# Turning u with VectorE and HBM scratch, h issued up to four tiles early, and w_out left to two engines

**Profiler page.** The page is one execution under the profiler, slowest core; times in us unless marked ns, Lnnn a source line. Parts: engine busy times, 40 slices in busy tenths (PEclk is TensorE's granted clock), DMA queues, the critical chain, the costliest instruction groups (busy, mean ns, idle before and its releaser), DMA issues.

```text
span 372.6 us, 11118 instructions
## 1 busy us (share of the span) xinstructions
PE 307.8 (83%) x4588; PEld 226.2 (61%) x4588; DVE 179.7 (48%) x291; ACT 159.3 (43%) x269; POOL 92.9 (25%) x220
## 2 busy tenths in 40 slices
PE   1485769778888579997734999999999999999995
PEld 1364546556565332331312788888888888888884
DVE  0444335455462148200126665766757757657540
ACT  1223223444434322130066456556556565565551
POOL 3131111131310000000078332332422423324220
PEclk9997588999998988999685699999999999999999
DMA  7979877999996898999900010010010110100101
GB/s 313 360 251 357 302 246 264 337 367 381 419 366 204 328 396 296 429 429 411 394 11 0 0 59 29 28 56 28 28 56 28 47 38 28 56 28 28 56 30 57
DMA packets 14617, 70.23 MB, mean 188 GB/s; under 512 B 1536, under 2 KB 1664, under 8 KB 12928
## 3 DMA queue, kind: packets, MB, share of 16 engines
q1 hardware_dynamic: 14592, 69.87, 49.1%
HBM read 63.58 MB, written 6.29 MB: 188 GB/s over the span
## 4 chain that ended last, share of the span: by engine, by line
PE 60%; issue 29%; DMA 4%; POOL 2%; DVE 2%; ACT 2%; SPq 0%; POOLq 0%; ACTq 0%
PE psum L864 36%; PE psum L878 5%; PE psum L616 5%; PE psum L650 3%; PE psum L687 3%; PE psum L851 3%; PE psum L635 2%; DMA qk<-in_qk_dram 2%; DMA fixed<-in_fixed_dram 2%; POOL wraw L303 1%; PE psum L627 1%; PE psum L674 1%; POOL kW L292 1%; ACT e_sb L434 1%; DVE negmax L587 1%
## 5 line engine op out<-in xcount | busy, mean ns | idle before, releaser
L864 PE MATMUL psum<-Wh,utH 128*128 128x512 f32 x192 | 77.9, 406 | 0.8 <-DVE utL L578 0.8
L864 PE MATMUL psum<-Wl,utH 128*128 128x512 f32 x192 | 75.9, 395 | 0.0
L864 PE MATMUL psum<-Wh,utL 128*128 128x512 f32 x192 | 75.7, 394 | 0.0
L578 DVE TENSOR_TENSOR utL<-psum,utH 128x512 fp32r<-128x512 f32 x48 | 33.1, 691 | 56.8 <-ACT utH L443 56.8
L434 ACT ACTIVATE e_sb<-psum,negmax 128x1024 f32<-128x1024 f32 x24 | 26.8, 1117 | 37.8 <-DVE negmax L587 37.8
L864 PEld LDWEIGHTS psum<-Wh,utH 128*128 128x128 f32 x192 | 36.6, 191 | 8.3 <-DVE utL L578 1.5
L864 PEld LDWEIGHTS psum<-Wl,utH 128*128 128x128 f32 x192 | 36.6, 191 | 7.9
L292 POOL COPY kW<-qk 128x1344 f32<-128x1344 f32 x16 | 21.0, 1310 | 80.6 <-DMA qk<-in_qk_dram 80.6
L864 PEld LDWEIGHTS psum<-Wh,utL 128*128 128x128 f32 x192 | 36.7, 191 | 6.9
L616 PE MATMUL psum<-kW,qk 64*32 64x64 f32 x1536 | 22.9, 261 | 15.4 <-DMA fixed<-in_fixed_dram 7.8
L465 DVE TENSOR_REDUCE nmax<-psum 128x12 f32<-128x768 f32 x16 | 15.3, 957 | 37.7 <-PE psum L616 37.7
(11 more groups left out here) (110 smaller groups left out, 418.0 us busy)
## 6 DMA issues: line engine op xcount, KB each, us to landing
qk<-in_qk_dram SPq DMA_DIRECT2D x16, 784.0 KB, 7.3
vW<-in_v_dram SPq DMA_DIRECT2D x16, 780.0 KB, 6.3
ring<-in_w_dram SPq DMA_DIRECT2D x24, 512.0 KB, 7.2
slot<-in_w_dram SPq DMA_DIRECT2D x6, 2048.0 KB, 11.4
ring<-in_w_dram SPq DMA_DIRECT2D x3, 2048.0 KB, 12.5
out_dram<-o_sb SPq DMA_DIRECT2D x24, 256.0 KB, 2.0
slot<-in_w_dram SPq DMA_DIRECT2D x2, 1024.0 KB, 11.5
w_in_sb<-in_w_in_dram SPq DMA_DIRECT2D x2, 1024.0 KB, 16.0
```

The source lines that it names most:

```text
L578: dve.tensor_tensor(utL[:, pp, cs, :].rearrange("p c t -> p (c t)"), psum[:, 4 + half, :], utH[:, pp, cs, :].bitcast(F32).rearrange("p c t ...
L864: last = pe.matmul(psum[:, 6 + p, :], a[:, p, c, :], w[:, c, :], start=(c == 0 and a is utH and w is Wh), stop=(c == FC2 - 1 and w is Wl))
```

**Old kernel.**

| what | value |
| --- | --- |
| median of three executions | 379.55 us (375.2 to 382.85) |
| profiled execution, its own time | 374.38 us |
| its span | 372.6 us |
| busy in the span: PE, DVE, ACT, POOL | 307.8, 179.7, 159.3, 92.9 us |
| PE busy in 214 to 354 us | 100% of the time, at a granted clock of 1.00 |
| granted clock in 195 to 205, 205 to 214 us | 0.50, 0.69 |
| from h of one tile to h of the next, 295.63 to 302.42 us | 6.79 us |
| start to start of two products in a steady tile | 0.227 us |
| one `utL` subtraction of VectorE, 128 x 512; its u and maximum passes, 128 x 1024 | 0.69; 1.21 us |
| last write to Mst by VectorE ends | 190.06 us |
| output store, issue to landing, median | 2.0 us |

**Computes.**

```python
x = attention(q, k, v, mem_k, mem_v)             # chunked, 3072 tokens x 512
x = soft_moe(x, phi, w1, w2)                     # 8 experts, 32 slots; returns c @ slot_out
h = x @ w_in                                     # 3072 x 1024
e = np.exp(h - np.max(h, axis=-1, keepdims=True))
solu = h * e / (np.sum(e, axis=-1, keepdims=True) + 1e-09)
mu = np.mean(solu, axis=-1, keepdims=True)
var = np.mean((solu - mu) ** 2, axis=-1, keepdims=True)
out = ((solu - mu) / np.sqrt(var + 1e-06) * g_ln) @ w_out    # 3072 x 512
```

**Modification.** From tile 5 on (the sixth), VectorE turns u in 32 x 32 blocks into `blocks`; SyncE writes it to a scratch tensor in HBM and reads it back by four transfers into `uT`, with the blocks in their places. ScalarE rounds `uT` into `utH`, and GpSimd, no longer VectorE, subtracts for `utL`. Tiles 0 to 4 are turned by TensorE as before. TensorE issues h of tile i and then all products of tile i-4; in the first tiles the order is written out by hand, and products of the first tile with `Wl` come after those with `Wh`. GpSimd no longer touches w_out: ScalarE scales and rounds each piece in one instruction, and VectorE makes `Wl` in one.

```diff
+
+        (blocks, uT), _ = layout(A, [("blocks", [P, 2, F2], F32), ("uT", [P, 2, 4, F2 // 4], F32)])
+        turned_dram = nc.dram_tensor("turned_dram", (2, P, F2), F32).ap()
...
+        BY_PE = 5
+        FIRST = 9
...
+            step(FIRST, FIRST % 2)
+            with engine.Fori((FIRST + 1) // 2, OT // 2 - 1) as j:
+                step(j * 2, 0)
+                step(j * 2 + 1, 1)
+            for i in range(OT - 2, OT + 5):
+                step(i, i % 2)
+
+        def has(i, lag):
+
+            return not isinstance(i, int) or i - lag < OT
...
+            def store(k, p):
+                sp.wait_ge(y_evac, k + 1)
+                sp.dma_start(out[bass.ds(k * P, P), :], o_sb[:, p, :]).then_inc(stored[p], 16)
+
+            def bounce(k, p):
+                sp.wait_ge(turned, k - (BY_PE - 1))
+                wait(sp, ut_in[p], k * 32 - 32 * halved(p))
+                sp.dma_start(turned_dram[p], blocks[:, p, :]).then_inc(sent[p], 16)
+                sp.wait_ge(sent[p], k * 8 - (8 * halved(p) - 16))
+                if not (isinstance(k, int) and k < BY_PE + 2):
+                    sp.wait_ge(lo_pool, k * 2 - (2 * BY_PE + 2))
+                for to in range(4):
+                    sp.dma_start(uT[to * 32:(to + 1) * 32, p],
+                                 turned_dram[p].rearrange("(q f) (to c) -> to f q c", q=4, to=4)[to])\
+                        .then_inc(ut_in[p], 16)
+
+            def tile(i, p):
+                pp = 1 - p
+                if has(i, 5):
+                    store(i - 5, pp)
+                if has(i, 1):
+                    bounce(i - 1, pp)
...
-            for c in range(W_ACT, FC2):
-                pool.wait_ge(wout_in[c // (FC2 // 2)], 16)
-                pool.tensor_scalar(wraw[:, c, :], wraw[:, c, :], g_sb[:, c:c + 1], None, ALU.mult)\
-                    .then_inc(w_scaled_pool, 1)
-            def lows(first, last):
-
-                for c in range(first, last):
-                    pool.wait_ge(w_high, c + 1)
-                    pool.tensor_tensor(Wl[:, c, :], wraw[:, c, :], Wh[:, c, :].bitcast(F32), ALU.subtract)\
-                        .then_inc(w_low, 1)
-
-            lows(0, 1)
+            def low(k, p):
+
+                for half in range(2):
+                    cs = slice(4 * half, 4 * half + 4)
+                    pool.wait_ge(hi_done, k * 2 + (1 + half))
+                    pool.wait_ge(y_ready, k - 1)
+                    pool.tensor_tensor(utL[:, p, cs, :].rearrange("k c (q t) -> k c q t", q=4),
+                                       uT[:, p].rearrange("k q (c t) -> k c q t", c=FC2)[:, cs],
+                                       utH[:, p, cs, :].bitcast(F32).rearrange("k c (q t) -> k c q t", q=4),
+                                       ALU.subtract).then_inc(lo_pool, 1)
...
+            def scales(k, p):
+
+                pool.wait_ge(sq_done, k + 1)
+                pool.tensor_tensor(st[:, 0:1], esum[:, p, :], cst[:, 0:1], ALU.add).then_inc(sstep, 1)
+                pool.wait_ge(sstep, k * 5 + 1)
+                pool.tensor_tensor(st[:, 1:2], st[:, 0:1], st[:, 0:1], ALU.mult).then_inc(sstep, 1)
+                pool.tensor_tensor(st[:, 3:4], ssq[:, p, :], cst[:, 2:3], ALU.mult).then_inc(sstep, 1)
+                pool.wait_ge(sstep, k * 5 + 3)
+                pool.tensor_tensor(st[:, 2:3], st[:, 1:2], cst[:, 1:2], ALU.mult).then_inc(sstep, 1)
+                pool.wait_ge(sstep, k * 5 + 4)
+                wait(pool, s_ready, k)
+                pool.tensor_tensor(st[:, 4:5], st[:, 2:3], st[:, 3:4], ALU.add).then_inc(sstep, 1)
+                pool.wait_ge(sstep, k * 5 + 5)
+                wait(pool, y_evac, k - 1)
+                pool.tensor_tensor(scale[:, p, :], st[:, 4:5], cst[:, 3:4], ALU.pow).then_inc(s_ready, 1)
+
+            def restage(i):
+                pool.wait_ge(h_ready, i - 1)
+                stage(i, i % 2)
+
+            def tile(i, p):
+                pp = 1 - p
+                if has(i, -1) and not (isinstance(i, int) and i + 1 >= OT):
+                    pool.wait_ge(h_ready, i)
+                    stage(i + 1, pp)
+                if has(i, 3):
+                    low(i - 3, pp)
+                if has(i, 1):
+                    scales(i - 1, pp)
...
             pool.wait_ge(ct_out, NG)
-            pool.wait_ge(m_sum, 2)
             for i in range(2):
                 stage(i, i)
-            lows(1, 4)
-            pool.wait_ge(h_ready, 1)
-            stage(2, 0)
-            lows(4, FC2)
-
...
                 for c in range(first, last):
-                    if c < W_ACT:
-                        act.wait_ge(wout_in[c // (FC2 // 2)], 16)
-                        act.activation(wraw[:, c, :], wraw[:, c, :], ACT.Copy, scale=g_sb[:, c:c + 1])\
-                            .then_inc(w_scaled_act, 1)
-                        act.wait_ge(w_scaled_act, c + 1)
-                    else:
-                        act.wait_ge(w_scaled_pool, c - W_ACT + 1)
-                    act.activation(Wh[:, c, :], wraw[:, c, :], ACT.Copy).then_inc(w_high, 1)
+                    act.wait_ge(wout_in[c // (FC2 // 2)], 16)
+                    act.activation(Wh[:, c, :], wraw[:, c, :], ACT.Copy, scale=g_sb[:, c:c + 1]).then_inc(w_high, 1)
 
             act.wait_ge(m_mm, 2)
             act.activation(Mpart[:, 512:1024], psum[:, 1, :], ACT.Copy).then_inc(m_part_act, 1)
-            prepare(0, 1)
+            prepare(0, 2)
             for n in range(2):
                 act.wait_ge(m_sum, n + 1)
                 act.activation(Mst[0:2 * NS, n * 512:(n + 1) * 512], psum[0:2 * NS, 4 + n, :], ACT.Copy)\
                     .then_inc(m_high, 1)
-            prepare(1, 4)
...
+            def squares(i, p):
+
+                act.wait_ge(uc_ready, i + 1)
+                wait(act, sstep, i * 5 - 7)
+                wait(act, sq_done, i)
+                act.activation(junk[:], u_sb[:, p, :], ACT.Square, accum_out=ssq[:, p, :]).then_inc(sq_done, 1)
...
+            def high(k, p):
+
+                act.wait_ge(ut_in[p], k * 32 - (32 * halved(p) - 64))
+                act.wait_ge(y_ready, k - 1)
+                for half in range(2):
+                    cs = slice(4 * half, 4 * half + 4)
+                    act.activation(utH[:, p, cs, :].rearrange("k c (q t) -> k c q t", q=4),
+                                   uT[:, p].rearrange("k q (c t) -> k c q t", c=FC2)[:, cs], ACT.Copy)\
+                        .then_inc(hi_done, 1)
+
+            def evacuate(k, p):
+
+                act.wait_ge(y_ready, k + 1)
+                act.wait_ge(s_ready, k + 1)
+                wait(act, stored[p], k * 8 - 8 * p)
+                act.activation(o_sb[:, p, :], psum[:, 6 + p, :], ACT.Copy, scale=scale[:, p, :]).then_inc(y_evac, 1)
+
+            def tile(i, p):
+                pp = 1 - p
+                if has(i, 5):
+                    evacuate(i - 5, pp)
+                if has(i, 0):
+                    exps(i, p)
+                if has(i, 3):
+                    high(i - 3, pp)
+                if has(i, 1):
+                    squares(i - 1, pp)
...
+            def w_lows(first, last):
+
+                for c in range(first, last):
+                    dve.wait_ge(w_high, c + 1)
+                    dve.scalar_tensor_tensor(out=Wl[:, c, :], in0=wraw[:, c, :], scalar=g_sb[:, c:c + 1],
+                                             in1=Wh[:, c, :].bitcast(F32), op0=ALU.mult, op1=ALU.subtract)\
+                        .then_inc(w_low, 1)
...
+            def turn(k, p):
+
+                dve.wait_ge(uc_ready, k + 1)
+                if not (isinstance(k, int) and k < BY_PE + 2):
+                    dve.wait_ge(sent[p], k * 8 - 8 * halved(p))
+                dve.transpose(blocks[:, p, :].rearrange("f (to c t) -> f c to t", to=4, c=FC2),
+                              u_sb[:, p, :].rearrange("t (c to f) -> t c to f", c=FC2, to=4)).then_inc(turned, 1)
+
+            def tile(i, p):
                 pp = 1 - p
+                if has(i, 0):
+                    maxima(i, p)
+                if has(i, 1):
+                    turn(i - 1, pp)
+                if has(i, 0):
+                    weigh(i, p)
+                    centre(i, p)
+
+            w_lows(0, 2)
+            maxima(0, 0)
+            w_lows(2, 5)
+            weigh(0, 0)
+            centre(0, 0)
+            w_lows(5, 6)
...
+            def hidden(i, p):
+
+                pe.wait_ge(ct_staged, i + 1)
+                wait(pe, u_done, i - 1)
+                for n in range(2):
+                    last = pe.matmul(psum[:, 2 * p + n, :], ctile[:, p, :], Mst[:, n * 512:(n + 1) * 512],
+                                     start=True, stop=True)
+                last.then_inc(h_ready, 1)
...
-                if y:
-                    products(0)
-                if t:
-                    pp = 1 - p
-                    pe.wait_ge(uc_ready, i)
-                    for half in range(2):
-                        wait(pe, lo_done, i * 2 - 3 + half)
```

(272 more changed lines are left out.)

**Effect.** The kernel now needs 14.6% more time.

| | before | after |
| --- | --- | --- |
| median | 378.56 us (375.2 to 382.85, 4 runs) | 432.99 us (430.65 to 434.11, 4 runs) |
| ratio, 95% interval | | 1.146 (1.136 to 1.157) |
| span of the profiled execution | 372.6 us | 430.8 us |

A forecast was written before the change was run, and what follows sets the result against it. TensorE was taken to bound the kernel where the change acts; 15 us from steady tiles plus 4 us at the start, off 379.55, gave 360.5 us, taken as 361 for some slips, 8 times in 10 between 355 and 370.

The forecast's parts named there:

- TensorE bounds the last stage, 6.79 us a tile: From 214 us on TensorE is full; a tile's 6.79 us are 5.44 products, 0.79 transposes, 0.56 h and seams.
- Nineteen tiles lose 0.79 us of transposes: Tiles 5 to 23 on TensorE: about 6.0 us each without transposes, 15 us saved in all, if other engines keep up.
- The clock: TensorE's products: no separate term for a clock change; products counted at 0.227 us apart.
- The way through HBM stays hidden: 0.5 MB out and in has more than two tiles' time, 12 us, against 2.0 us for an output store to land.
- The start gains 4 us: First tile's h, with GpSimd free of w_out, can start 4.5 us earlier, at 190.1 us; 4 us of it counted.
- The strongest way to the other side: GpSimd's subtractions and VectorE's passes slow each other every tile: 19 tiles at 7.1 us, about 382 us; slower given 0.05.

**Why the forecast of 361 us was wrong, and what took 72 us more.**

The kernel went from 378.56 to 432.99 us. The main cause: `scale` kept two buffers while the products moved from two to four tiles behind h. GpSimd then finishes the scale of one tile only when ScalarE has copied out the output of the tile two before, which has only just been multiplied; behind that step, in GpSimd's order, stand the staging of the next h and the subtraction that the next products need. The trace had GpSimd wait 99.3 us for that copy, 17 times, and TensorE idle or on h for 3.2 us between the products of two tiles. With four buffers for `scale` in place of two, and loop bodies of four tiles so that the buffer can be named, the kernel took 360.33 us, ratio to before 0.950 (0.944 to 0.955). With two buffers, loop bodies of two tiles and the wait alone gone, because the output was copied out unscaled, it took 358.96 us (one run).

Step by step:

- **TensorE bounds the last stage, 6.79 us a tile.** Right for the kernel before.
- **Nineteen tiles lose 0.79 us of transposes, so a tile costs some 6.0 us, if the other engines keep up.** This is the step that failed, at its condition. It was tested by adding up each engine's work (GpSimd 4.7 us, VectorE 4.2, or 5.1 if its centring is slowed, all under 6.0). The sums were about right: with four scale buffers, where a tile took 5.89 us, GpSimd was busy 15.38 us of 20, 4.5 us a tile, and VectorE 17.47 us of 20, 5.1 a tile; in the kernel after, with two, GpSimd was busy only 7.68 us of 20. But no engine had too much to do; three of them waited for each other in a ring, 10.29 us round. What had to be asked for each wait was how many tiles apart its two sides are after the change. `scales(i-1)` waits for the output of tile i-3, and `tile` on TensorE now issues products of tile i-4. With the ring cut, by four scale buffers, a tile took 5.89 us over six tiles, a little under the forecast, and 6.25 on average over the eight after them.
- **The clock.** The forecast left it at its upper level. In the steady tiles each gap of 3.2 us in the products was followed by one product that took 0.59 us and six at 0.43 us, the pace of 1.2 GHz, before products at 0.23 us, that of 2.4 GHz; the granted clock was 0.84 over these stretches and 1.00 with four buffers. It makes 1.64 of the 3.50 us lost per tile, so nearly half of the loss is the price of the gap, beyond the gap. The Trainium skill, TensorE: Matmul & The Clock Gate, section What's actually happening, gives the two levels as 1.2 GHz for an idle and 2.4 GHz for a busy engine; the trace agrees, with 0.43 and 0.23 us for 512 columns.
- **The way through HBM stays hidden.** Right for the measured kernel: without the transfers it took 435.12 us (one run), no less. But the forecast gave this way two tiles' time, 12 us, against an output store's 2.0 us, and there it missed a second wait. In the profile after, the 0.5 MB take 3.6 us out and each of the four transfers back 3.0 us, and SyncE, in order, waits for its write to land before it issues the transfers back and the next tile's write. With four scale buffers one turn of SyncE took 6.20 us on average, over half of it such waits (53.6 us in 100), where TensorE alone needs 5.89. The early tiles ran on the lead that the first transfers had; once it was used up, TensorE followed SyncE.
- **The start gains 4 us.** Right: 4.8 us from the copy of Mpart to the first product.
- **The strongest way to the other side was named as GpSimd and VectorE slowing each other, 382 us.** Wrong in mechanism and in size: with all these passes in place and the wait gone the kernel took 358.96 us. The effect exists, but small: GpSimd's subtraction took 1.27 us in the kernel after and 1.43 us on average with four buffers, where VectorE works beside it, and VectorE's centring 0.75 us and 0.99 us on average, at worst 1.82. The Trainium skill, SBUF — State Buffer, section SBUF: two separate sides, has the two engines share a pair of ports that one instruction holds to its end; a subtraction that grows by part of another pass agrees with that, but no run here singles it out.

The account closes on the two profiled executions. From the h just before the products of the sixth tile to the end of the span the kernel after took 191.8 us (239.0 to 430.8), the kernel before 131.3 (241.3 to 372.6): 60.5 us lost. The kernel after reached that h 2.3 us earlier, so the spans differ by 58.2 us. The medians differ by 54.4 us; the profiled execution of the kernel before, 374.38 us, was faster than its median, 378.56. What stays untested is SyncE's share with four scale buffers: it is read from the trace, and no run took the way through HBM away from that kernel. It is small, some 3 us over the fourteen tiles (85.4 us in place of 14 times 5.89).

**What to carry to other kernels.**

When a consumer is moved more tiles behind its producer, count the buffers of everything that lives in between, down to a 128 x 1 scalar, and rewrite each "wait until the old one is read" with the new distance. Then follow every engine's program order past such a wait: what stands behind it, on an engine with time to spare, can be what the bounding engine needs next. An engine that issues transfers in order has such waits too: here a write's landing, 3.6 us, stood in every turn of SyncE. Sums of busy time find an overloaded engine, never a ring of waits; the sign of a ring in a profile is large idle time in front of a tiny operation while no engine is full.

**What the hardware showed.**

VectorE's transposition of 128 x 1024 floats in 32 x 32 blocks took 1.235 us on average, about as long as its maximum and u passes over 1024 columns (1.22 us), from which the forecast had taken its length. The Trainium skill, Vector Engine (DVE) Microarchitecture Reference, section The reshape front-end and per-opcode configuration, says that the blocks are turned in a stream of one element per cycle and lane; the equal times agree.

TensorE without products for 3.2 us in each 10.3 us had its granted clock brought down in every tile (0.84 on average over the stretch); before the change, with no such gap, it was 1.00.
